# Token tiles in natural order instead of three interleaved tokens per partition

**Profiler page.** The page is one execution under the profiler, slowest core; times in us unless marked ns, Lnnn a source line. Parts: engine busy times, 40 slices in busy tenths (PEclk is TensorE's granted clock), DMA queues, the critical chain, the costliest instruction groups (busy, mean ns, idle before and its releaser), DMA issues.

```text
span 777.5 us, 12902 instructions
## 1 busy us (share of the span) xinstructions
PE 764.8 (98%) x4614; PEld 704.1 (91%) x4614; DVE 403.3 (52%) x738; ACT 276.8 (36%) x577; POOL 201.7 (26%) x258
## 2 busy tenths in 40 slices
PE   8999999999999999999999999999999999999998
PEld 7889999999999999998999989999999887888886
DVE  7877777777776558531132214112113387337733
ACT  4456666665665533301111111111113453014401
POOL 4133233332243573377000000000013146003300
PEclk9999999999999989999999999999999999999999
DMA  5333323233221500360000000000031000010001
GB/s 116 65 86 87 85 68 84 64 79 88 70 59 29 191 1 1 102 224 1 1 0 0 0 0 1 0 0 0 1 118 59 14 1 0 25 58 0 0 13 67
DMA packets 55569, 36.14 MB, mean 46 GB/s; under 512 B 40048, under 2 KB 48240, under 8 KB 55024
## 3 DMA queue, kind: packets, MB, share of 16 engines
q1 hardware_dynamic: 52720, 26.76, 12.0%
q0 software_dynamic: 2816, 8.94, 4.4%
HBM read 27.03 MB, written 3.15 MB: 39 GB/s over the span
## 4 chain that ended last, share of the span: by engine, by line
PE 90%; DVE 7%; issue 1%; ACT 1%; POOL 1%; DVEq 0%; POOLq 0%; ACTq 0%
PE PS L579 87%; DVE mneg L1227 2%; PE PS L594 1%; DVE ops L1207 1%; DVE Z L1323 1%; PE PS L900 1%; PE PS L846 1%; PE PS L942 1%; PE PS L868 1%; DVE fold L1310 0%; DVE Y L1330 0%; DVE ops L1197 0%; DVE Y L1331 0%; DVE ops L1194 0%; POOL vr L537 0%
## 5 line engine op out<-in xcount | busy, mean ns | idle before, releaser
L579 PEld LDWEIGHTS PS<-vn,E 128*128 128x128 f32 x1152 | 140.9, 192 | 1.6 <-ACT E L1000 1.4
L579 PE MATMUL PS<-vn,E 128*128 128x65 f32 x1152 | 140.6, 271 | 1.2 <-ACT E L1000 1.2
L1413 DVE SCALAR_TENSOR_TENSOR hL<-PS,hH 128x384 fp32r<-128x384 f32 x64 | 35.7, 557 | 201.5 <-ACT hH L1123 201.5
L579 PE MATMUL PS<-ops 98*128 98x384 f32 (+1 forms) x576 | 128.3, 354 | 1.9 <-DVE mneg L1227 1.5
L1227 DVE TENSOR_REDUCE mneg<-PS 128x1 f32<-128x768 f32 x96 | 91.8, 957 | 52.2 <-PE PS L579 51.0
L1123 ACT ACTIVATE hH<-PS 128x384 fp32r<-128x384 f32 x64 | 31.5, 492 | 231.4 <-PE PS L579 231.4
L1000 ACT ACTIVATE E<-PS 128x384 f32<-128x384 f32 x192 | 83.7, 487 | 77.6 <-PE PS L579 76.2
L579 PEld LDWEIGHTS PS<-ops 98*128 98x128 f32 (+1 forms) x576 | 96.5, 190 | 4.0 <-DVE mneg L1227 2.0
L579 PE MATMUL PS<-unTH,W1L 128*128 128x384 f32 x256 | 86.4, 337 | 0.0
L579 PE MATMUL PS<-unTH,W1H 128*128 128x384 f32 x256 | 86.2, 337 | 0.0
L579 PE MATMUL PS<-unTL,W1H 128*128 128x384 f32 x256 | 85.9, 336 | 0.0
(11 more groups left out here) (177 smaller groups left out, 1315.1 us busy)
## 6 DMA issues: line engine op xcount, KB each, us to landing
ops<-ops POOLq DMA_DIRECT2D x28, 192.0 KB, 3.0
W1R<-in_moe_w_ch_dram SPq DMA_DIRECT2D x16, 256.0 KB, 2.7
W2R<-in_moe_w_ch_dram SPq DMA_DIRECT2D x4, 1024.0 KB, 6.8
qk<-in_k_dram SPq DMA_DIRECT2D x32, 96.0 KB, 2.7
qk<-in_q_dram SPq DMA_DIRECT2D x32, 96.0 KB, 2.7
vn<-in_v_dram SPq DMA_DIRECT2D x32, 96.0 KB, 2.7
out_dram<-X SPq DMA_DIRECT2D x12, 256.0 KB, 2.1
WsgR<-in_moe_w_sg_dram SPq DMA_DIRECT2D x1, 2304.0 KB, 8.2
```

The source lines that it names most:

```text
L579: return pe.matmul(dst, lhs, rhs, start=start, stop=stop, **kw)
L1413: dve.scalar_tensor_tensor(M1["hL"][:, f % 2, :], PS[:, f % 2, 0:HALF], 0.0, rd(M1["hH"][:, f % 2, :]), ALU.max, ALU.subtract).then_inc(hl ...
```

**Starting point.**

- median of the timed runs: 779.59 us
- span of the profiled execution: 777.5 us
- TensorE matmul busy: 764.8 us (98%)
- VectorE / ScalarE / GpSimd busy: 403.3 / 276.8 / 201.7 us
- share of TensorE in the chain that ended last: 90%
- second transform, batch 0 / batch 1: 300.6 to 313.3 us / 324.9 to 337.6 us
- first transform of batch 1: 313.3 to 323.0 us
- value sum of the last head: last step starts / first read by TensorE: 256.9 us / 273.8 us
- time-row tables T1: first issue / first read by TensorE: 253.6 us / 286.2 us

**Computes.**

```python
# q, k, v: (2, 8, 768, 64); all float32
bits    = (q @ proj > 0), (k @ proj > 0)              # 6 hash bits per query and key
mask    = bucket(q) == bucket(k)                      # other pairs get -1e9
attn    = softmax(where(mask, q @ k.T / 8, -1e9))
x       = (attn @ v) -> (2, 768, 512)                 # tokens x features

mixed   = real(fft(fft(x, axis=tokens), axis=features))
u       = x + mixed
x       = u + relu(layernorm(u) @ w_ch1) @ w_ch2      # 512 -> 2048 -> 512

u, g    = split(gelu(x @ w_in))                       # 512 -> 512 + 512
g       = layernorm(g) * g_ln
g       = einsum('ts,bsd->btd', w_sg, g) + b_sg       # mixes the 768 tokens
out     = x + (u * g) @ w_out
```

**Modification.** Partition p of tile c now holds token 128c + p of its half. All loads by token (q, k, v, the token-mixing weights and their bias) and the store of the result follow this order. The second transform takes 128 adjacent columns of G or M as weights instead of every third one, and so do the transposes of the token-mixing weights. The tables T1 still come from the host in the old order, so each is loaded by nine DMAs with a stride of three partitions instead of by one contiguous DMA.

```diff
+TABLE_LOADS = 2 * TH * TH
 def token_tiles(ap):
-    return ap.rearrange("(a p c) n -> p a (c n)", a=2, c=TH)
+    return ap.rearrange("(t p) n -> p t n", p=P)
...
                         sp.dma_start(A["qk"][:, s, a * TH:(a + 1) * TH, c:c + D],
-                                     src[g][half(a), :].rearrange("(p c) d -> p c d", c=TH)
+                                     src[g][half(a), :].rearrange("(c p) d -> p c d", c=TH)
                                      ).then_inc(qk_in[s][a], 16)
...    # v likewise
-            sp.dma_start(M2["bsg"][:, :, :], b_sg.rearrange("(a p c) -> p a c", a=2, c=TH)).then_inc(bsg_in, 16)
+            sp.dma_start(M2["bsg"][:, :, :], b_sg.rearrange("(a c p) -> p a c", a=2, c=TH),
+                         allow_slow_non_contiguous=True).then_inc(bsg_in, 16)
...
-            sp.dma_start(R2["WsgR"][:, :, :].rearrange("p (a c) n -> p a (c n)", a=2),
-                         token_tiles(w_sg)).then_inc(wsg_in, 16)
+            sp.dma_start(R2["WsgR"][:, :, :], token_tiles(w_sg)).then_inc(wsg_in, 16)
...
-            out_v = out.rearrange("b (a p c) n -> (b a) c p n", a=2, c=TH)
+            out_v = out.rearrange("b (a c p) n -> (b a) c p n", a=2, c=TH)
...
+            def load_token_table(table, source):
+                rows = source.rearrange("p (a c n) -> p a c n", a=2, c=TH)
+                for tile_of in range(TH):
+                    for c in range(TH):
+                        first = (c - P * tile_of) % TH
+                        count, row = len(range(first, P, TH)), (tile_of * P + first) // TH
+                        pool.dma_start(table[first::TH, :, tile_of, :, :].rearrange("p a s n -> p a (s n)"),
+                                       rows[row:row + count, :, c, :]).then_inc(tab1_in, 16)
...
-                    for dst, src in ((A["T1H"], t1_hi), (A["T1L"], t1_lo)):
-                        pool.dma_start(dst[:, :, :, :, :].rearrange("p a c s n -> p (a c s n)"), src).then_inc(tab1_in, 16)
+                    load_token_table(A["T1H"], t1_hi)
+                    load_token_table(A["T1L"], t1_lo)
...    # second_transform: 12 matmuls per tile, 144 in all
-                rows = slice(c, c + TH * (P - 1) + 1, TH)
+                rows = tile(c)
...
-            pe.wait_ge(tab1_in, 32)
+            pe.wait_ge(tab1_in, 16 * TABLE_LOADS)
...    # token_weights: 36 transposes
-                    at = a * HALF + c
-                    last = pe.transpose(PS[:, 5 + n % 3, tile(c)], R2["WsgR"][:, r, at:at + TH * (P - 1) + 1:TH], ident[:, :])
+                    last = pe.transpose(PS[:, 5 + n % 3, tile(c)], R2["WsgR"][:, r, tile(a * TH + c)], ident[:, :])
```

More of the change, by code:

```diff
@@ L339, in load_v @@
                     sp.dma_start(A["vn"][:, s, a * TH:(a + 1) * TH, 0:D],
-                                 v_h[g][half(a), :].rearrange("(p c) d -> p c d", c=TH)).then_inc(v_in[s], 16)
+                                 v_h[g][half(a), :].rearrange("(c p) d -> p c d", c=TH)).then_inc(v_in[s], 16)
             def load_w1(f, s):
```

**Effect.** New time over old: 1.0207, so slower.

The kernel after takes 795.36 us (median of 4 runs, 794.62 to 796.04) against 779.60 us before, a ratio of 1.0207 with a 95% interval of 1.0191 to 1.0223: slower by 16 us, and outside the range that was predicted.

A forecast was written before the change was run, and what follows sets the result against it. The prediction took TensorE, busy for 98% of the span, to bound the kernel. Second-transform gains of 2.1 + 3.8 = 5.9 us, with the table loads off the path, gave 773.8 us, range 771.3 to 777.0.

The forecast's parts named there:

- The gain: Second transform, 144 matmuls: adjacent weight columns cut 0.176 us a matmul to 0.12 to 0.125, about 7.5 us, half per batch.
- wait 1.5 us for the last split of Y: Batch 1's first transform reaches GpSimd's last split of Y at 314.5 us; the split ends near 316.0.
- 5.9 us of net gain: Second transform: 2.1 us from batch 0's half after the wait, plus 3.8 us from batch 1's half.
- The transposes of the token-mixing weights: Transposes on TensorE: already start 0.106 us apart, like those of adjacent columns, so they give nothing.
- The price of an issue: Table loads on GpSimd: 18 issues instead of 2, each 0.55 to 0.6 us, push later work by 9 to 10 us.
- The slack: GpSimd before the last head's mean: value sum ends near 267 us, read at 273.8, so the delay is off the path.
- The way to the other side: Strided issues hold GpSimd 1.5 us each, value sum at about 283 us, TensorE idles 9 us: 783 us; chance of slower 0.07.

**Why the prediction was wrong.**

**The main cause.** The forecast was 773.8 us, between 771.3 and 777.0, and the kernel took 795.36 us. The two tables T1, constants of the Fourier transform over tokens, were loaded in 18 strided loads, 12 of them over 43 partitions. They held GpSimd for 33.3 us instead of 1.15 us, just before it was to make the value sum of the last head (which TensorE turns into a mean) and to split Y, the input of the Fourier transform, into a high and a low part. TensorE idled 16.24 us for the first of these. With the 18 loads put back to two, and all else of the change kept, the kernel took 772.16 us instead of 795.36; with the 18 loads alone put into the old kernel it took 801.97 us instead of 779.6. The loads cost 22 to 23 us, and the rest of the change gains about 7.

**The gain was right.** The prediction said that a weight load from every third column sets the pace of the second transform (the Fourier transform over features, 144 matmuls), 0.176 us a matmul, and that adjacent columns give 0.12 to 0.125. Measured were 188 ns for the load instead of 262, and 8.72 us for 72 matmuls, 0.121 us each. It said that batch 1's first transform would then wait 1.5 us for the last split of Y; it waited 1.19. Its 773.8 us is the time of the kernel without the 18 loads, 772.16, to 1.6 us. That is close in part by chance: it had 5.9 us of net gain from the second transform, the traces give 6.3 (8.1 us less in its two halves, less waits of 0.40 and 1.20 us and small shifts), and a further 1.0 us came ahead of the transform, where the granted clock was low for about 3 us instead of 6. The transposes of the token-mixing weights gave next to nothing, as it said (nine of them took 0.95 us before and 0.90 after), though their weight load fell from 200 to 140 ns: there the load was not what set the pace. The Trainium skill ("SBUF — State Buffer", section "Door 1: The DMA port swizzle") says that reads may be strided at no cost up to 4 float32 elements; this trace does not bear that out for weight loads, where a stride of three float32 elements cost 74 ns in the second transform and 60 ns in the transposes. The measurement decides.

**The price of an issue was wrong.** This is the step that failed first. The prediction took 0.55 to 0.6 us for each of the 18 issues, from contiguous loads of 128 partitions, and so 9 to 10 us of delay in which no engine would have to wait. Six loads, of 42 partitions, took 0.62 us; the twelve of 43 took 1.58 us each and left 1,296 packets of 4 bytes each. That the 43 is to blame, and not the stride or the number of loads, is shown: 30 strided loads of 42 and of 1 partition, with the same data, took 0.6 us each and left 384 small packets instead of 15,552, and the kernel took 778.75 us. Why 43 partitions cost more is not shown.

**A stop in the queue was missing.** Before the 18th load GpSimd stood still for 10.57 us (9.4 us in the old kernel with the same loads, 9.6 us with TensorE kept busy), while the DMA engines worked off the loads; it went on when they were nearly idle (busy share 0.81 from 272 to 276 us, 0.05 from 284 to 285). Nine of these loads, or 30 without the small packets, had no such stop. That a bound on outstanding packets is behind it fits this, but no run varied it alone.

**The slack was read from one reader only.** The prediction took GpSimd's delay to be free until 273.8 us, when TensorE reads the value sum. There is a second way, by the split of Y on GpSimd, Z and Y on VectorE, and ScalarE, which works in order and has the last exponentials behind the rounding of Y. With the table loads at 17.8 us TensorE waited only 0.73 us for the sum, and yet the kernel took 6.6 us longer than with two loads. The trace has TensorE wait 6.73 us for the last exponentials, against 1.25 us with two loads; a longer time at half clock behind that wait is most of the rest. The free hold lies between 12.0 us, which cost nothing measurable (773.15 us), and 17.8 us.

**The way to the other side was named, but priced too low.** The prediction gave it as issues of 1.5 us, an idle time of 9 us and 783 us. The mechanism is the one that happened, at nearly this length of an issue (1.58 us, in 12 of the 18). It fell short by 12 us. The idle time was 16.24 us and not 9, since the stop of 10.57 us came on top of issues of 22.7 us, where it had 27 us of issues and no stop. The stretch from the mean to the second transform, which it left as it was, grew by 7.2 us more. In the kernel after this growth is the half clock behind the idle time: TensorE worked without a pause from the mean to the Fourier transform, and took 20.9 us for it where it had taken 12.5. But the clock is not all that the delay can cost. With TensorE kept busy during its wait, and so at full clock until its next one, the kernel took 793.39 us, with times that overlap those of the kernel after. Only 2.4 us of the 7.2 came back in the trace, because TensorE then waited 5.21 us for the last exponentials, by the second way.

**What to carry to other kernels.**

Before loads are split on an engine that also computes, price each issue by its own shape, not by that of another load, and look at how many partitions each piece covers: here 42 partitions cost 0.62 us, 1 partition about 0.6 us, and 43 cost 1.58 us. For an engine that is to be held up, follow all of its next products to their readers, by way of engines that work in order, and not only the next one; slack is the least of these. When a delay costs in two ways that overlap, removing one shows only what the other leaves: here 2.4 us of 7.2. Where the host makes a constant table anyway, let it write the order that the chip needs.

**What the runs showed of the hardware.**

- A load by GpSimd's software queue over 43 partitions (two runs of 1,552 bytes in each) holds it for 1.58 us and adds 1,296 packets of 4 bytes; over 42 partitions it holds it 0.62 us and adds none, over 1 partition about 0.6 us and adds 32. The step between 42 and 43 was not expected, and its reason is open.
- After 17 strided loads, 11 of them of 43 partitions, the next issue waited about 10 us, in three kernels.
- A weight load of 128 columns with a stride of three float32 elements took 262 ns against 188 (second transform), and 200 against 140 (transposes). The first changed the pace of the matmuls from 0.176 to 0.121 us, the second hardly (0.106 to 0.100 us).
- With TensorE idle for 16 us the granted clock fell from 2.4 to 1.2 GHz and stayed there until about 315 us, some 25 us after work had begun again.
- A short wait came before a low clock as well: in the kernel before, TensorE waited 1.25 us until 284.87 us, and the granted clock was 0.50 from 287 to 293 us. With 2 loads and the same wait it was 0.50 from 288 to 291 us.
